# Bucket attention in cycles of one query tile, with three rooms of probabilities

### What is the reference?

```python
q_bucket, k_bucket = ...                       # signs of q @ proj, k @ proj as 6-bit numbers
scores = scale * np.matmul(q, k.transpose(0, 1, 3, 2))
scores = np.where(q_bucket[:, :, :, None] == k_bucket[:, :, None, :], scores, -1e9)
attn = np.exp(scores - np.max(scores, axis=-1, keepdims=True))
attn = attn / (np.sum(attn, axis=-1, keepdims=True) + 1e-09)
x = np.matmul(attn, v)                         # -> (1536, 512)
logits = x @ phi                               # 32 slots; softmax over tokens and over slots
x = c @ experts(d.T @ x)                       # c, d: the two softmaxes of logits
h = x @ w_in
return (h - np.tanh(h)) @ w_out
```

### What was edited?

Each engine's loop goes over cycles of one query tile (both heads) in place of steps of one unit. In a cycle TensorE makes the scores of both units, turns the first unit of the cycle before, weighs, turns an output back, and turns the second unit of the cycle before. The probabilities have three rooms in place of two. Logits are made by two tiles in place of three. ScalarE does one step of the next pair's preparation in each of the six cycles. Constants are laid out more closely to make room.

```diff
-LT = 3
+LT = 2
+GROUPS = TILES // LT
+GROUP_ALL = GROUPS * PAIRS - 1
...
-    phi8 = sb("phi8", [P, PAIRS, 2, SLOTS])
+    phi4 = sb("phi4", [P, KT, 2, SLOTS])
...
-    probs = sb("probs", [P, 2, S])
+    probs = sb("probs", [P, 3, S])
...
-            if r in (3, 7) and p + 1 < PAIRS:
-                return p + 1, (r - 3) // 4
+        def bits_in(c):
+
+            p, r = divmod(c, TILES)
+            if r in (2, 4) and p + 1 < PAIRS:
+                return p + 1, r // 2 - 1
             return None
...
-            def prepare(w):
-
-                p, r = divmod(w, UNITS)
-                for h in range(2):
-                    for n, what in enumerate((high_k, high_q, scale_q)):
-                        if p + 1 < PAIRS and r == 2 + 4 * h + n:
-                            what(p + 1, h)
+            def prepare(c):
+
+                p, r = divmod(c, TILES)
+                if p + 1 < PAIRS:
+                    for n, what in enumerate((high_k, high_q, scale_q, high_k, high_q, scale_q)):
+                        if r == (n if p else (1, 2, 3, 3, 4, 5)[n]):
+                            what(p + 1, n // 3)
...
-                if u >= 2:
-                    act.wait_ge(pt_written, 2 * u - 2)
+                if u >= 3:
+                    act.wait_ge(pt_written, 2 * u - 4)
...
-                act.activation(probs[:, h].rearrange("p (a n) -> p a n", a=2),
+                act.activation(probs[:, u % 3].rearrange("p (a n) -> p a n", a=2),
...
-            for w in range(UNIT_ALL + 4):
-                if w < UNIT_ALL:
-                    exp_unit(w)
-                if w % 2 == 0 and w >= 4:
-                    copy_ot((w - 4) // 2)
-                if 1 <= w <= UNIT_ALL:
-                    copy_pt(w - 1)
-                prepare(w)
...
+            for c in range(3, OUT_ALL + 2):
+                if is_unit(2 * c - 2):
+                    copy_pt(2 * c - 2)
+                for u in (2 * c, 2 * c + 1):
+                    if is_unit(u):
+                        exp_unit(u)
+                copy_ot(c - 2)
+                if is_unit(2 * c - 1):
+                    copy_pt(2 * c - 1)
+                prepare(c)
...
+            def cycle(c):
+                for u in (2 * c, 2 * c + 1):
+                    if is_unit(u):
+                        row_max(u)
+                if bits_in(c):
+                    stage_bits(*bits_in(c))
+                if is_unit(2 * c - 2):
+                    copy_pt(2 * c - 2)
+                keep_output(c - 3)
+                if c <= OUT_ALL:
+                    denominators(c - 1)
+                    inverses(c - 1)
+                if is_unit(2 * c - 1):
+                    copy_pt(2 * c - 1)
...
-            def step(w):
-                if 2 <= w + 1 < UNIT_ALL:
-                    scores(w + 1)
-                if 1 <= w <= UNIT_ALL:
-                    turn_probs(w - 1)
-                if w % 2:
-                    if bits_step(w):
-                        take_bits(*bits_step(w))
-                    if 3 <= w < UNIT_ALL + 3:
-                        weigh((w - 3) // 2)
-                elif w >= 4:
-                    turn_output((w - 4) // 2)
+            def cycle(c):
+                for u in (2 * c, 2 * c + 1):
+                    if is_unit(u):
+                        scores(u)
+                if is_unit(2 * c - 2):
+                    turn_probs(2 * c - 2)
+                if bits_in(c):
+                    take_bits(*bits_in(c))
+                if c <= OUT_ALL:
+                    weigh(c - 2)
+                turn_output(c - 3)
+                if is_unit(2 * c - 1):
+                    turn_probs(2 * c - 1)
+                if c == OUT_ALL + 1:
+                    weigh(c - 2)
```

More of the change, by code:

```diff
@@ L73, in sb @@
         return t
-    const = sb("const", [P, 2 * P + SLOTS + 2])
+    c_cols, rv_cols, st_cols, small_cols = P + SLOTS + 2, 4 * TILES, 16, 7 * SLOTS + 2
+    stats = sb("stats", [P, c_cols + rv_cols + st_cols + small_cols])
+    const = stats[:, 0:c_cols]
     ident = const[:, 0:P]
[L78 to L81, removed]
-    phi8 = sb("phi8", [P, PAIRS, 2, SLOTS])
-    rv = sb("rv", [P, 2 * TILES, 2])
-    st = sb("st", [P, 16])
-    small = sb("small", [P, 8 * SLOTS])
+    fold4 = const[:, P:P + SLOTS]
+    bit_shift = const[:, P + SLOTS:P + SLOTS + 1]
+    ones = const[:, P + SLOTS + 1:P + SLOTS + 2]
+    rv = stats[:, c_cols:c_cols + rv_cols].rearrange("p (t h) -> p t h", h=2)
+    st = stats[:, c_cols + rv_cols:c_cols + rv_cols + st_cols]
+    small = stats[:, c_cols + rv_cols + st_cols:c_cols + rv_cols + st_cols + small_cols]
+    phi4 = sb("phi4", [P, KT, 2, SLOTS])
     region_x = at[0]
     x = sb("x", [P, PAIRS * TILES * P])
+    ring_n = sb("ring_n", [P, OWN - RUN, KT, 512])
     region_lg = at[0] + 4 * TOK * SLOTS
-    logits = sb("logits", [P, TOK + 4 * LT, SLOTS])
+    logits = sb("logits", [P, 2 * TOK, SLOTS])
     lsum = logits[:, 0:TOK]
     lg = logits[:, TOK:TOK + 4 * LT].rearrange("p (a h t) s -> p a h t s", a=2, h=2)
-    ring_n = sb("ring_n", [P, OWN - RUN, KT, 512])
-    region_a = at[0]
+    xt = sb("xt", [P, LT, P])
+    proj32 = sb("proj32", [D, 32])
+    region_w = at[0]
+    region_a = region_w + 512
     bits = sb("bits", [P, HALF], F32R)
@@ L106, in bucket_attention_soft_moe_tanh_ffn @@
     vn = (vn_even, vn_odd)
-    bits_h1 = nc.alloc_sbuf_tensor_at("bits_h1", [P, HALF], F32R, offset=at[0] + 4 * S)
-    probs = sb("probs", [P, 2, S])
+    bits_h1 = nc.alloc_sbuf_tensor_at("bits_h1", [P, HALF], F32R, offset=at[0] + 8 * S)
+    probs = sb("probs", [P, 3, S])
     pt = sb("pt", [P, 2, 2, S])
-    xt = sb("xt", [P, LT, P])
-    proj32 = sb("proj32", [D, 32])
     slot_bytes = 4 * KT * 512
@@ L131, in bucket_attention_soft_moe_tanh_ffn @@
     assert at[0] == region_x + 4 * PAIRS * TILES * P
-    si = nc.alloc_sbuf_tensor_at("si", [P, 512], F32, offset=region_phi)
+    si = nc.alloc_sbuf_tensor_at("si", [P, 512], F32, offset=region_lg + 4 * KT * SLOTS)
+    assert region_lg + 4 * KT * SLOTS + 4 * 512 <= region_w
     dd = nc.alloc_sbuf_tensor_at("dd", [P, TOK, SLOTS], F32, offset=region_lg)
@@ L242, in unit, with is_unit @@
             return p, r % 2, r // 2
-        def bits_step(w):
-            p, r = divmod(w, UNITS)
-            if r in (3, 7) and p + 1 < PAIRS:
-                return p + 1, (r - 3) // 4
-            return None
+        def bits_in(c):
+            p, r = divmod(c, TILES)
+            if r in (2, 4) and p + 1 < PAIRS:
+                return p + 1, r // 2 - 1
+            return None
+        def is_unit(u):
+            return 0 <= u < UNIT_ALL
         STEPS = CHUNKS * FT
@@ L285, in bucket_attention_soft_moe_tanh_ffn @@
         joined_before = [0]
-        for g in range(2 * PAIRS):
-            joined_before.append(joined_before[g] + (2 if g // 2 % KT else 1))
+        for g in range(GROUP_ALL):
+            joined_before.append(joined_before[g] + (2 if g // GROUPS % KT else 1))
         def bank_of(J):
@@ L360, in _ @@
             load_v(1)
-            sp.dma_start(phi8[:, :, :, :], phi).then_inc(c_phi, 16)
+            sp.dma_start(phi4[:, :, :, :], phi).then_inc(c_phi, 16)
             next_raw(1)
@@ L430, in add_logits @@
             def add_logits(g):
-                p, half = divmod(g, 2)
-                b, t0 = p // KT, half * LT
+                p, part = divmod(g, GROUPS)
+                b, t0 = p // KT, part * LT
                 into = lsum[:, b * TILES + t0:b * TILES + t0 + LT, :]
@@ L448, in _ @@
                     low_k(p, h)
-                    if h == 0 and p > 1:
-                        add_logits(2 * p - 3)
+                    if p > 1:
+                        add_logits(GROUPS * (p - 2) + 1 + h)
                     scale_bits(p, h)
                     low_q(p, h)
-                add_logits(2 * p - 2)
-            for g in range(2 * PAIRS - 3, 2 * PAIRS - 1):
+                add_logits(GROUPS * (p - 1))
+            for g in range(GROUPS * (PAIRS - 2) + 1, GROUP_ALL):
                 add_logits(g)
@@ L522, in copy_ot @@
                 act.wait_ge(pv_done, n + 1)
+                if n and n % LT == 0:
+                    act.wait_ge(x_written, n)
                 act.activation(xt[:, n % LT], ox[:, 0:P], ACT.Copy).then_inc(ot_copied, 1)
@@ L542, in _ @@
                 first_query_masks(h)
-            for w in range(UNIT_ALL + 4):
-                if w < UNIT_ALL:
-                    exp_unit(w)
-                if w % 2 == 0 and w >= 4:
-                    copy_ot((w - 4) // 2)
-                if 1 <= w <= UNIT_ALL:
-                    copy_pt(w - 1)
-                prepare(w)
+            exp_unit(0)
+            exp_unit(1)
+            for c in (1, 2):
+                copy_pt(2 * c - 2)
+                exp_unit(2 * c)
+                copy_pt(2 * c - 1)
+                exp_unit(2 * c + 1)
+                prepare(c)
+            copy_ot(0)
+            for c in range(3, OUT_ALL + 2):
[7 more added lines that the diff above has]
```

(83 more changed lines are left out.)

### What did one profiled run look like?

The page is one execution under the profiler, slowest core; times in us unless marked ns, Lnnn a source line. Parts: engine busy times, 40 slices in busy tenths (PEclk is TensorE's granted clock), DMA queues, the critical chain, the costliest instruction groups (busy, mean ns, idle before and its releaser), DMA issues.

```text
span 456.4 us, 9725 instructions
## 1 busy us (share of the span) xinstructions
PE 443.9 (97%) x3491; PEld 356.4 (78%) x3491; DVE 341.9 (75%) x780; ACT 353.0 (77%) x677; POOL 162.2 (36%) x230
## 2 busy tenths in 40 slices
PE   8999999999999999999999999889999999999996
PEld 7788888898888888988988534355788888888885
DVE  4777677767867776777776576379999899979991
ACT  7787888878878888788776154188999999999961
POOL 4242551633515525245000010025455455535530
PEclk9999999999999999999999999989999999999999
DMA  8228329175283471842954999930000200020002
GB/s 310 74 56 307 101 46 348 38 231 182 47 316 83 120 274 40 278 141 48 394 226 162 378 422 421 419 157 0 2 0 1 93 1 2 0 93 0 1 1 92
DMA packets 23743, 67.37 MB, mean 148 GB/s; under 512 B 2704, under 2 KB 11792, under 8 KB 18576
## 3 DMA queue, kind: packets, MB, share of 16 engines
q1 hardware_dynamic: 23472, 66.60, 41.1%
q10 hardware_dynamic: 224, 0.16, 0.1%
HBM read 58.09 MB, written 3.15 MB: 134 GB/s over the span
## 4 chain that ended last, share of the span: by engine, by line
PE 91%; DMA 4%; DVE 2%; ACT 1%; issue 1%; SPq 0%; POOL 0%; DVEq 0%; ACTq 0%; POOLq 0%
PE b L1010 15%; PE b L995 14%; PE b L1200 10%; PE b L1201 10%; PE b L1202 10%; PE b L982 9%; PE b L983 7%; DMA ring_b<-in_w 4%; PE b L1118 3%; PE b L965 3%; PE b L1187 2%; PE b L1028 2%; PE b L1052 1%; PE b L1032 1%; PE b L1226 1%
## 5 line engine op out<-in xcount | busy, mean ns | idle before, releaser
L753 DVE TENSOR_REDUCE st<-b 128x1 f32<-128x768 f32 x96 | 91.4, 952 | 57.9 <-PE b L983 57.9
L465 POOL TENSOR_TENSOR uu<-uu,sq 128x256 f32<-128x256 f32 x94 | 70.8, 776 | 103.2 <-ACT uu L602 103.2
L508 ACT ACTIVATE probs<-b,st 128x768 f32<-128x768 f32 x96 | 95.0, 989 | 11.1 <-DVE st L756 7.9
L519 ACT ACTIVATE pt<-b 128x512 f32<-128x512 f32 x96 | 56.9, 592 | 36.2 <-PE b L995 36.2
L995 PE MATMUL b<-const,probs 128*128 128x128 f32 x576 | 78.8, 273 | 0.0
L1200 PE MATMUL b<-woh,gh 128*128 128x512 f32 x192 | 76.0, 396 | 0.0
L1201 PE MATMUL b<-wol,gh 128*128 128x512 f32 x192 | 75.2, 392 | 0.0
L982 PE MATMUL b<-kt,qt 96*128 96x384 f32 x192 | 74.1, 386 | 0.8 <-ACT probs L508 0.5
L995 PEld LDWEIGHTS b<-const,probs 128*128 128x128 f32 x576 | 66.6, 141 | 5.5 <-DVE pt L765 0.3
L426 POOL TENSOR_TENSOR kt<-raw,kt 64x256 fp32r<-64x256 f32 x48 | 33.8, 728 | 99.2 <-ACT kt L478 99.2
L983 PE MATMUL b<-kt,qt 128*128 128x384 f32 x192 | 65.3, 340 | 0.0
(11 more groups left out here) (132 smaller groups left out, 780.1 us busy)
## 6 DMA issues: line engine op xcount, KB each, us to landing
ring<-in_w SPq DMA_DIRECT2D x16, 1024.0 KB, 9.2
ring_b<-in_w SPq DMA_DIRECT2D x9, 1024.0 KB, 8.1
raw<-in_k SPq DMA_DIRECT2D x16, 384.0 KB, 4.3
raw<-in_q SPq DMA_DIRECT2D x16, 384.0 KB, 4.3
ring_n<-in_w SPq DMA_DIRECT2D x4, 1024.0 KB, 11.4
wo_raw<-in_w_out SPq DMA_DIRECT2D x4, 1024.0 KB, 9.6
win<-in_w_in SPq DMA_DIRECT2D x4, 1024.0 KB, 12.1
ring_x<-in_w SPq DMA_DIRECT2D x3, 1024.0 KB, 9.7
```

Source lines behind the costliest of these rows:

```text
L465: ins = pool.tensor_tensor(uu[:, r, cols], uu[:, r, cols], sq[:, r, cols], ALU.mult)
L508: act.activation(probs[:, h].rearrange("p (a n) -> p a n", a=2), score[h][:, :].rearrange("p (a n) -> p a n", a=2)[:, :, 0:HALF], ACT.Exp, ...
L519: act.activation(pt[:, n % 2, h, 0:PT_A], turned(u)[:, 0:PT_A], ACT.Copy).then_inc(pt_a, 1)
L753: dve.tensor_reduce(neg, score[h][:, :].rearrange("p (a n) -> p a n", a=2)[:, :, 0:HALF], AX.XY, ALU.max, negate=True).then_inc(max_done, 1)
```

### How long did it take before?

| | before |
|---|---|
| median of 3 runs | 458.75 us (457.12 to 458.78) |
| profiled execution, span | 456.4 us |
| TensorE busy | 443.9 us (97%), of 40.0 us from 60 to 100: 39.97 |
| TensorE weight loads | 356.4 us (78%) |
| VectorE / ScalarE / GpSimd busy | 341.9 / 353.0 / 162.2 us (75 / 77 / 36%) |
| chain that ended last | TensorE 91%, DMA 4%, VectorE 2%, ScalarE 1% |
| granted clock | 1.00 in all stretches up to 290 us |

### What was predicted before the run?

The prediction took TensorE to bound the attention. To 458.75 us it added seven boundary waits of 3.3 us (23.1 us), less 2 us taken back by the regrouping, giving 480 us, with a range of 471 to 489.

### Faster or slower?

New time over old: 1.0774, so slower.

The changed kernel takes 493.78 us (493.07 to 495.04, 4 runs), against 458.56 us for the kernel before on the same chip: a ratio of 1.0774, 95% interval 1.0750 to 1.0798, slower by 35.2 us. The prediction was 480 us with a range up to 489.

The account below looks back on a forecast made before the run.

Parts of the forecast that it names:

- The wait at the boundaries: At each of seven boundaries between pairs, TensorE waits 3.3 us for the low part of head 1's queries: 23.1 us.
- A wait costs what it lasts: Behind the seven boundaries: each wait adds only its 3.3 us, and the attention's cycle stays at 4.51 us.
- The regrouped cycle, 2 us back: In the attention: of about 4.6 us that the weighing waits for copied probabilities, the new order takes back 2 us.
- The strongest case against a slower kernel: Fewer switches between kinds of products save 0.48 us in each of 48 cycles, giving 458 us; chances: faster 0.06, same 0.04.

### Why the prediction had the place and the way right, and the size wrong

The main cause: the new order scales head 1's queries at the very end of a pair, and GpSimd's low part of them, which head 1's first scores need, comes too late. At each of the seven boundaries between pairs TensorE stands about 3 us, and then it works at half clock for a while. With head 1's preparation, whose last step is that scaling, one cycle earlier, the kernel took 459.26 us, and the 34.5 us between that and 493.78 are both costs together. That the scaling alone is enough was seen in the kernel before: with nothing but this instruction moved to the end of the pair it took 482.37 us and not 458.47.

- **The wait at the boundaries: right.** The prediction followed the copy of the last turned probabilities, the scaling (0.83 us) and the subtraction (2.10 us), took off the work that TensorE has left meanwhile, and came to a wait of 3.3 us at each boundary, 23.1 us in all. The trace after shows 20.8 us in seven waits of up to 3.0 us, all ended by that subtraction. Measured from the first to the last exponential of the attention, the waits cost 22.5 us: 253.1 us with each wait filled by 26 useless transposes, so that the clock stayed at 1.00, less 230.6 us with the preparation one cycle earlier.
- **A wait costs what it lasts: this step failed.** The prediction multiplied seven waits by their length and let the work behind each run at the pace of the rows before, 4.51 us a cycle at clock 1.00. No row before has such a wait in the attention, so none showed what a wait does to the clock. After the first wait the stretch from 44.5 to 48 us has a granted clock of 0.54; the weighing behind the second took 2.76 us and not 1.46. With the waits filled by 26 transposes each, the kernel took 481.48 us and not 493.78, and the exponentials span 253.1 us and not 265.5: the clock costs 12.4 us of the attention. That term was missing, and it is most of the 14 us between the forecast and the measured time. The clock was at half for 27.3 us; TensorE was busy for 26.7 of them, and its products took 1.8 to 1.9 times as long as at full clock (0.32 us for 0.18, 2.76 for 1.46). The Trainium skill (TensorE: Matmul & The Clock Gate, Terms) puts the penalty at the throttled time times the share of pulses held back; by that rule 27.3 us at half clock cost 13.7 us, an estimate. The 12.4 us measured lie a little below it.
- **The regrouped cycle, 2 us back: this step failed too.** The prediction took them from the wait of the weighing for copied probabilities. That wait did not shrink. In the stretch from 15 to 285 us it was 4.3 us before (first row), 8.5 us in the changed kernel, and 8.9 us with the preparation one cycle earlier (second row):

```profile
PEld b L1010 <- ACT pt L519: 4.3, 7, 0.6
PEld b L1044 <- ACT pt L528: 8.9, 15, 0.6
```

The attention did get shorter with the preparation earlier, by 2.9 us (230.6 us against 233.5, first to last exponential), but elsewhere: a plain cycle went from 4.51 to 4.45 us, and 48 times 0.06 us are 2.9. Before, its scores are made in two groups of 0.82 and 0.79 us, the second between these rows, and after it in one group of 1.50 us (50.19 to 51.69); turning the blocks and the output takes back 0.05 us of that.

```profile
127.97 0.42 PE L982 MATMUL b<-kt,qt 96*128 96x384 f32 x1
...
128.76 0.82 PE L995 MATMUL b<-const,probs 128*128 128x128 f32 x6
```

For the kernel as a whole the 2 us were too many. From the last exponential to the experts' input (`sit`) it is 13.0 us before, 15.2 us both after and with the preparation earlier, so 2.2 of the 2.9 us only moved: more work is left behind the last exponential. Net, regrouping, third room and logits by two are together worth nothing that can be measured: the kernel with the preparation earlier stands at 1.0012 times the kernel before, interval 0.9984 to 1.0039.
- **The strongest case against a slower kernel**, 0.48 us less in every cycle because kinds of products switch less often, showed only in small: the scores made in one group save 0.11 us of each cycle, 0.06 net.
- **The range** of 471 to 489 us allowed for longer or shorter waits, not for a second cost that each of them sets off. With the clock's 12.4 us, and the 2 us left out, the forecast would have been 494.

### What carries over to other kernels?

Where TensorE is the bound, price an idle stretch twice: its length, and the slower clock that can follow it. Here it followed every wait of 3.0 us, most of 2.2 us and none of 1.5 us. When a loop is regrouped, follow each engine's last item in the period to its first reader in the next: here one instruction of 0.83 us in each pair, too late by one cycle, cost 34.5 us, and the rest of the change cost nothing that can be measured. Where such a wait can't be removed, filling it with useless transposes gave back a third of the loss, but moving the preparation gave back all of it.

### What did the runs show of the hardware?

- TensorE's granted clock fell to half behind all seven idle stretches of 3.0 us, behind five of seven of 2.2 us, and behind none of seven of 1.5 us. A stretch at half clock was 3.4 us long, once 6.8 us. So a wait can cost nothing further, or up to 1.7 us more for each 3.4 us at half clock. Why two waits of 2.2 us left the clock alone, no run here shows.
- Transposes kept the clock at 1.00 as well as other work: 26 of them, 2.9 us, at each boundary left the granted clock at 1.00 from 15 to 270 us. The Trainium skill (TensorE: Matmul & The Clock Gate, Part 1) says that the clock has two levels, 1.2 and 2.4 GHz, set by how busy TensorE has been recently; the trace agrees in that its clock is granted at 1.00 or 0.50 and at nothing between, and a score product takes 0.18 us at the one and 0.32 us at the other.
